# Second layer of a two-layer MoE kernel: first product as seven block products, with five block sums on VectorE

## The diff under test

Layer two takes tiles of 512 tokens and pairs of hidden blocks. For a pair, `h` is a product of a 2 by 2 block matrix (two hidden blocks by two halves of the 512 inputs) with another (two halves of the inputs by two halves of 256 tokens). It is made from seven block products instead of eight; the sums of weight blocks and of input blocks are made ahead on GpSimd during layer one and stored to HBM. Some of the products are added up in PSUM by TensorE itself; the rest takes one ScalarE copy (`keep_p1`) and five additions of 128 by 256 elements on VectorE (`make_u2`, `make_u3`, `make_c22`, `make_c21`, `make_c12`). The polynomial and the quotient are worked on 512 columns at a time, in a slightly different form, still six ScalarE and seven VectorE operations a block.

```diff
+TILE_B = 512
+HALF_B = TILE_B // 2
+TILES_B = BATCH * SEQ // TILE_B
+STEPS_B = TILES_B * PAIRS
+UNITS_B = 2 * STEPS_B
+LAG_B = 5
+WEIGHTS_OF = {P1: A11, P6: S2, P2: A12, P7: S3, P5: S1, P4: A22, P3: S4}
...
+    UPPER, LOWER = (6, 4), (7, 5)
...
         @block.tensor
...
+            def product(n, i):
...
+                upper, lower = psum[:, UPPER[n % 2], :], psum[:, LOWER[n % 2], :]
+                to = {P1: upper[:, 0:HALF_B], P2: upper[:, 0:HALF_B], P5: upper[:, HALF_B:], P3: upper[:, HALF_B:],
+                      P6: lower[:, 0:HALF_B], P7: lower[:, 0:HALF_B], P4: lower[:, 0:HALF_B]}[i]
+                for k in range(2):
...
+                    nc.tensor.matmul(to, hi, high, start=(i in (P1, P6) and k == 0), stop=False, skip_group_check=True)
+                    nc.tensor.matmul(to, hi, low, start=False, stop=False, skip_group_check=True)
+                    last = nc.tensor.matmul(to, lo, high, start=False, stop=(k == 1), skip_group_check=True)
+                last.then_inc(product_ready[i], 1)
+
+            def step_b(n):
...
+                    pe.wait_ge(h_free, STEPS_A + 2 * n - 2)
+                product(n, P1)
+                gemm2_block(2 * n, 0)
+                gemm2_block(2 * n, 1)
+                product(n, P6)
+                pe.wait_ge(p1_ready, n + 1)
+                product(n, P2)
+                gemm2_block(2 * n, 2)
+                pe.wait_ge(u2_ready, n + 1)
+                product(n, P7)
+                product(n, P5)
+                gemm2_block(2 * n, 3)
+                gemm2_block(2 * n + 1, 0)
+                gemm2_block(2 * n + 1, 1)
+                pe.wait_ge(c22_ready, n + 1)
+                product(n, P4)
+                product(n, P3)
+                gemm2_block(2 * n + 1, 2)
+                gemm2_block(2 * n + 1, 3)
...
         @block.scalar
...
+            def magnitude(k):
+                if k % 2 == 0:
+                    act.wait_ge(c21_ready, k // 2 + 1)
+                else:
+                    act.wait_ge(c12_ready, k // 2 + 1)
+                act.wait_ge(quad_ready, k)
+                nc.scalar.activation(absh, psum[:, bank_of(k), :], ACT.Abs).then_inc(abs_ready, 1)
+
+            def linear(k):
+                act.wait_ge(abs_ready, k + 1)
...
+                nc.scalar.activation(quad[k % 2], absh, ACT.Identity, scale=cf[:, 7:8], bias=cf[:, 6:7]
+                                     ).then_inc(linear_ready, 1)
...
+            def keep_p1(n):
+                act.wait_ge(product_ready[P1], n + 1)
+                act.wait_ge(c21_ready, n)
...
+                nc.scalar.copy(p1_kept, psum[:, UPPER[n % 2], 0:HALF_B]).then_inc(p1_ready, 1)
...
+            def step_b(n):                            # the order, with k = 2 * n - 2
+                    magnitude(k)
+                    linear(k)
+                    keep_p1(n)
+                    cubic(k)
+                    round_g(k - 2)
+                    root(k)
+                    square(k)
+                    magnitude(k + 1)
+                    linear(k + 1)
+                    cubic(k + 1)
+                    round_g(k - 1)
+                    root(k + 1)
+                    square(k + 1)
...
         @block.vector
...
+            def quadratic(k):
+                dve.wait_ge(linear_ready, k + 1)
+                nc.vector.tensor_tensor(quad[k % 2], quad[k % 2], absh, ALU.mult).then_inc(quad_ready, 1)
...
+            def low(k):
+                dve.wait_ge(g_hi_ready, STEPS_A + k + 1)
+                nc.vector.tensor_tensor(g2_lo[:, k % G_SLOTS, :], gact, g2_hi[:, k % G_SLOTS, :].bitcast(F32),
+                                        ALU.subtract).then_inc(g_lo_ready, 1)
...
+            def make_u2(n):
+                dve.wait_ge(product_ready[P6], n + 1)
+                dve.wait_ge(p1_ready, n + 1)
+                dve.wait_ge(c12_ready, n)
+                nc.vector.tensor_tensor(u2_kept, psum[:, LOWER[n % 2], 0:HALF_B], p1_kept, ALU.add).then_inc(u2_ready, 1)
...
+            def make_c21(n):
+                lower = psum[:, LOWER[n % 2], 0:HALF_B]
+                dve.wait_ge(product_ready[P4], n + 1)
+                nc.vector.tensor_tensor(lower, lower, p1_kept, ALU.add).then_inc(c21_ready, 1)
...
+            def step_b(n):                            # the order, with k = 2 * n - 2
+                    quadratic(k)
+                    correct(k - 1)
+                    low(k - 2)
+                    horner_first(k)
+                    make_u2(n)
+                    invert(k - 1)
+                    horner_second(k)
+                    activate(k - 1)
+                    quadratic(k + 1)
+                    correct(k)
+                    low(k - 1)
+                    make_u3(n)
+                    make_c22(n)
+                    horner_first(k + 1)
+                    invert(k)
+                    horner_second(k + 1)
+                    activate(k)
+                    make_c21(n)
+                    make_c12(n)
```

More of the change, by code:

```diff
@@ L195, in build @@
     g_used = S("g_used")
-    squares_ready = S("squares_ready")
+    y_ready = S("y_ready")
+    y_saved = S("y_saved")
+    y_summed = S("y_summed")
+    y_high_ready = S("y_high_ready")
+    y_split = S("y_split")
+    y_stored = [S(f"y_stored{j}") for j in range(2)]
+    product_ready = [S(f"product{i}_ready") for i in range(PRODUCTS)]
+    p1_ready = S("p1_ready")
+    u2_ready = S("u2_ready")
+    u3_ready = S("u3_ready")
+    c21_ready = S("c21_ready")
+    c22_ready = S("c22_ready")
+    c12_ready = S("c12_ready")
+    abs_ready = S("abs_ready")
+    linear_ready = S("linear_ready")
+    cubic_ready = S("cubic_ready")
     quad_ready = S("quad_ready")
@@ L200, in build, with w_at, stretches, y_stores @@
     seed_ready = S("seed_ready")
-    cubic_ready = S("cubic_ready")
-    horner_ready = S("horner_ready")
     corr_ready = S("corr_ready")
     inv_ready = S("inv_ready")
+    horner_ready = S("horner_ready")
     gact_ready = S("gact_ready")
-    y_ready = S("y_ready")
-    yh_saved = S("yh_saved")
-    yl_saved = S("yl_saved")
     o_ready = S("o_ready")
     o_saved = S("o_saved")
+    def w_at(f, half, low):
+        return w[:, f, 2 * half + low, :]
+    def stretches(t):
+        found, col = [], HALF * t
+        while col < HALF * (t + 1):
+            n = min(HALF * (t + 1), (col // HALF_B + 1) * HALF_B) - col
+            found.append((col // HALF_B, col % HALF_B, col - HALF * t, n))
+            col += n
+        return found
+    def y_stores(slot, count):
+        return 16 * sum(len(stretches(k // COMBOS)) for k in range(count) if k % 2 == slot)
+    def out_rows(m, j):
+        found, col, end = [], HALF_B * m + P * (j % 2), HALF_B * m + P * (j % 2) + P
+        begin = col
+        while col < end:
+            n = min(end, (col // HALF + 1) * HALF) - col
+            found.append((TILE * (col // HALF) + HALF * (j // 2) + col % HALF, col - begin, n))
+            col += n
+        return found
+    def out_stores(j, count):
+        return 16 * sum(len(out_rows(m, j)) for m in range(count))
+    def hidden_of(k):
+        return (k // 2) % PAIRS + (PAIRS if k % 2 == 0 else 0)
+    def bank_of(k):
+        return (LOWER if k % 2 == 0 else UPPER)[(k // 2) % 2]
     def half_of(st, j):
@@ new lines, in keep_first, with keep_second, store_y @@
+            def keep_first(b):
+                for k in range(4):
+                    store_piece(b, k)
+                if b + 1 < PAIRS:
+                    load_raw2(b + 1, 0)
+                    load_raw2(b + 1, 1)
+            def keep_second(b):
+                for k in (4, 5):
+                    store_piece(b, k)
+                if b + 1 < PAIRS:
+                    load_raw2(b + 1, 2)
+                    load_raw2(b + 1, 3)
+            def store_y(t):
+                for i in range(COMBOS):
+                    c, slot = Y_ORDER[i], (COMBOS * t + i) % 2
+                    sp.wait_ge(y_split, COMBOS * t + i + 1)
+                    for m, col, begin, n in stretches(t):
+                        sp.dma_start(x2_in[m, c, :, :, col:col + n],
+                                     y_parts[:, slot, :, :, begin:begin + n].rearrange("p l k n -> p (l k) n").bitcast(F32)
+                                     ).then_inc(y_stored[slot], 16)
@@ new lines, in load_out, with next_out, store_out @@
+            def load_out(k):
+                q, f = k % W_SLOTS, hidden_of(k)
+                for low in (0, 1):
+                    sp.dma_start(w_pairs[2 * q + low][:, 2 * IN_W:].bitcast(F32), w2_out[f, :, low, :]
+                                 ).then_inc(w2_out_loaded[q], 16)
+            def next_out(k):
+                if W_SLOTS <= k < UNITS_B:
+                    sp.wait_ge(g_used, STEPS_A + k - W_SLOTS + 1)
+                    load_out(k)
+            def store_out(m):
+                for j in range(OUT_BLOCKS):
+                    sp.wait_ge(o_saved, OUT_BLOCKS * m + j + 1)
+                    for row, begin, n in out_rows(m, j):
```

(177 more changed lines are left out.)

627 lines of the change are left out of this document (301 added, 326 removed).

## The computation

```python
x = _attn_ref(q, k, v, mem_k, mem_v)      # chunked attention, -> 3072 tokens x 512
# first layer, d_ff = 2048
h = x @ w_in                              # 512 -> 2048
g = np.maximum(0.01 * h, h)
x = g @ w_out                             # 2048 -> 512
# second layer, weights of its own
h = x @ w_in                              # 512 -> 2048: "the first product"
P = a[0] + a[1] * h + a[2] * h**2 + a[3] * h**3
Q = 1.0 + np.abs(b[0]) * np.abs(h) + np.abs(b[1]) * h**2
g = P / (Q + 1e-06)
out = g @ w_out                           # 2048 -> 512: "the second product"
```

## Baseline

| | |
|---|---|
| time, median of two runs | 1139.82 us |
| the profiled execution: time, span | 1138.88 us, 1138.8 us |
| TensorE busy (matmuls) | 1127.4 us, 99% |
| VectorE busy | 787.5 us, 69% |
| ScalarE busy | 588.8 us, 52% |
| GpSimd busy | 128.9 us, 11% |
| chain of work that ended last | 96% TensorE, 2% VectorE |
| 597 to 1127 us (layer two alone): VectorE, ScalarE busy | 457.1 us, 378.0 us of 530 us |
| granted TensorE clock, mean | 1.000 |

### Its profile

One profiled execution on the slowest core, in us unless ns is written; L12 is line 12 of the kernel. 1 busy time (PEld: TensorE's weight loads), 2 busy tenths in 40 slices (PEclk: granted clock), 3 DMA queues, 4 the chain that ended last, 5 costly groups with the idle time before them and its releaser, 6 DMA issues.

```text
span 1138.8 us, 23082 instructions
## 1 busy us (share of the span) xinstructions
PE 1127.4 (99%) x8881; PEld 1057.3 (93%) x8881; DVE 787.5 (69%) x1514; ACT 588.8 (52%) x1424; POOL 128.9 (11%) x130
## 2 busy tenths in 40 slices
PE   7999999999999999999999999999999999999998
PEld 6999999999999999999999999999999999999997
DVE  5665555655556655554228888888888888888887
ACT  4323333333343333333227677676777667776766
POOL 3991221111211111000000000000000000000000
PEclk9999999999999999999999999999999999999999
DMA  7662525335352254300975020020202002020000
GB/s 267 194 210 82 208 92 185 103 108 190 139 186 103 78 188 171 140 2 1 346 257 209 1 84 1 1 84 1 84 1 81 3 1 84 1 84 1 28 1 28
DMA packets 43017, 114.78 MB, mean 101 GB/s; under 512 B 4896, under 2 KB 5024, under 8 KB 42912
## 3 DMA queue, kind: packets, MB, share of 16 engines
q1 hardware_dynamic: 42912, 113.33, 28.5%
HBM read 77.66 MB, written 35.65 MB: 100 GB/s over the span
## 4 chain that ended last, share of the span: by engine, by line
PE 96%; DVE 2%; DMA 1%; ACT 1%; issue 1%; SPq 0%
PE psum L588 15%; PE psum L586 15%; PE psum L587 15%; PE psum L603 8%; PE psum L627 8%; PE psum L628 8%; PE psum L626 8%; PE psum L604 8%; PE psum L605 8%; PE psum L545 1%; PE psum L509 1%; DMA spare<-groups_in 1%; DVE g_lo L1053 0%; DVE scratch L1050 0%; ACT g_hi L805 0%
## 5 line engine op out<-in xcount | busy, mean ns | idle before, releaser
L586 PE MATMUL psum<-x_hi,w_hi 128*128 128x384 f32 x1016 | 340.8, 335 | 0.5 <-DVE scratch L1050 0.3
L588 PE MATMUL psum<-x_hi,w_lo 128*128 128x384 f32 x1016 | 341.2, 336 | 0.0
L587 PE MATMUL psum<-x_lo,w_hi 128*128 128x384 f32 x1016 | 340.3, 335 | 0.0
L586 PEld LDWEIGHTS psum<-x_hi,w_hi 128*128 128x128 f32 x1016 | 190.8, 188 | 6.7 <-issue 1.1
L587 PEld LDWEIGHTS psum<-x_lo,w_hi 128*128 128x128 f32 x1016 | 190.7, 188 | 5.4
L1050 DVE TENSOR_TENSOR scratch<-psum,scratch 128x384 f32<-128x384 f32 x128 | 71.3, 557 | 176.3 <-ACT scratch L799 174.8
L588 PEld LDWEIGHTS psum<-x_hi,w_lo 128*128 128x128 f32 x1016 | 190.6, 188 | 0.0
L603 PE MATMUL psum<-g_hi,w_hi 128*128 128x384 f32 x512 | 176.1, 344 | 0.0
L604 PE MATMUL psum<-g_lo,w_hi 128*128 128x384 f32 x512 | 171.2, 334 | 0.0
L605 PE MATMUL psum<-g_hi,w_lo 128*128 128x384 f32 x512 | 171.1, 334 | 0.0
L799 ACT ACTIVATE scratch<-psum 128x384 f32<-128x384 f32 x128 | 63.8, 498 | 180.2 <-PE psum L588 174.5
(11 more groups left out here) (95 smaller groups left out, 1488.2 us busy)
## 6 DMA issues: line engine op xcount, KB each, us to landing
scratch<-groups_in SPq DMA_DIRECT2D x23, 768.0 KB, 6.6
raw<-weights_in SPq DMA_DIRECT2D x64, 256.0 KB, 4.3
scratch<-groups_in SPq DMA_DIRECT2D x23, 512.0 KB, 5.1
w_hi_scratch<-w_high SPq DMA_DIRECT2D x32, 256.0 KB, 4.5
w_lo_scratch<-raw SPq DMA_DIRECT2D x32, 256.0 KB, 5.2
w_hi<-w_hi_scratch SPq DMA_DIRECT2D x32, 256.0 KB, 3.7
w_lo<-w_lo_scratch SPq DMA_DIRECT2D x32, 256.0 KB, 4.3
x_hi_scratch<-x_hi SPq DMA_DIRECT2D x8, 768.0 KB, 3.3
```

What stands on the lines that cost most here:

```text
L586: nc.tensor.matmul(bank, hi, x_hi[:, b, k, :], start=(k == 0), stop=False)
L587: nc.tensor.matmul(bank, hi, x_lo[:, b, k, :], start=False, stop=False)
L588: last = nc.tensor.matmul(bank, lo, x_hi[:, b, k, :], start=False, stop=(k == KT - 1))
```

## Timing with the edit

New time over old: 1.0621, so slower.

After the change the kernel takes 1210.82 us (median of two runs, 1209.39 and 1212.25) against 1139.82 us: 6.2% slower, ratio 1.0621 with a 95% interval of 1.059 to 1.0652. The profiled execution spans 1210.5 us against 1138.8 us, 71.7 us more.

A forecast was written before the change was run, and what follows sets the result against it. Layer two, bound by TensorE before, was to be set by VectorE's queue and waits at 11.8 us a step: 48 x (11.8 - 11.0) = +38 us, plus about 6 us, gives 1139.8 + 44 = 1184 us, range 1150 to 1210.

The forecast's parts named there:

- the mechanism in layer two's steps: Layer two: VectorE, with its in-order waits, sets a step at 11.8 us; TensorE, needing 10.35 us, waits for it.
- the release of a bank: Layer two's step: one of three places, with P7 and P4, where TensorE waits for VectorE; no separate size given.
- TensorE's cost: Layer two: a 256-column matmul costs about 0.115 us, so TensorE's need per step falls from 11.0 to 10.35 us.
- The rival: Layer two: 256-column matmuls cost 0.17 us, TensorE needs 12.7 us a step, about 1220 us; no chance of its own.
- VectorE's work: Layer two: VectorE's operations take 10.3 us a step before any wait, as much as TensorE.
- At the head of the step: Layer two: VectorE idles about 0.9 us while the quadratic awaits two dependent ScalarE operations on h.
- The later wait, for a rounding: Layer two's step: the low part on VectorE waits about 0.4 us for a rounding queued behind copy and cubic.
- the extra time of dependent sums: Layer two's step: dependent sums back to back on VectorE add 0.1 to 0.2 us.
- the last term of the sum: Outside the 48 steps' sum: about 6 us for longer fill, drain and output copies that delay ScalarE.
- The other side: Layer two: VectorE's waits vanish, TensorE sets 10.4 us a step, about 1115 us; faster by over 2% had chance 0.10.

## Looking back

### Why the prediction was wrong

It forecast 1184 us (1150 to 1210) and slower by over 2%; the kernel took 1210.82 us. The direction held, and so did the mechanism in layer two's steps; the size was off: 44 us forecast, 71 us measured.

**The main cause.** In layer two a step (two hidden blocks, 512 tokens) is set by VectorE's queue, which works in order and waits for ScalarE, and no longer by TensorE: it takes 12.03 us where the same work took 11.12 us before, though TensorE needs only 10.5 us. Over 48 steps that is 43.7 of the 71.7 us by which the profiled execution became longer. The forecast said so, and the runs showed it. TensorE waits for VectorE's sums as forecast (0.85 us a step for the one ahead of P4, less ahead of P7), but not for the release of a bank. With the same operations in another order, so that older work fills VectorE's waits, the kernel took 1161.65 us, 49 us less, more than those steps had lost. With a third of the matmuls of the seven products left out it took 1212.1 us, no less than with all of them.

**TensorE's cost.** A 256-column matmul was taken at 0.115 us and measured 0.119 us. The rival, that it costs the 0.17 us of a 384-column one and the kernel takes about 1220 us, fell: its time is close to the measured one by luck, for a reason that is not there. Weight loads stay hidden: after a wait two of them start 0.11 us apart (902.59 and 902.70 us), less than the 0.119 us of a matmul. The Trainium skill, page "TensorE: Matmul & The Clock Gate", section "LDWEIGHTS (loading the stationary operand)", gives columns / 1.2 in ns for a load, as an estimate 107 ns for 128 columns; the trace agrees with 0.11 us.

**VectorE's work.** Forecast 10.3 us a step, measured 10.36 us without the waits. The five sums cost 5 x 0.34 = 1.7 us. The new form of the polynomial paid for part of them: its 14 operations on 512 columns come to 10 x 0.60 + 4 x 0.66 = 8.6 us, where the kernel before needed 8/3 x (3 x 0.46 + 4 x 0.53) = 9.3 us for the same columns, in smaller pieces and with four operations of seven, not two, that read a coefficient.

**The waits, term by term.** At the head of the step 0.9 us were forecast and 1.26 us measured. The linear operation of the quadratic on ScalarE took 0.82 us, not 0.7 us: its scale and its bias are both read from a column, while a squaring of as many columns, from SBUF too but without either, took 0.63 us. The Trainium skill, page "ScalarE: Activation LUTs", section "What ACT_TABLE_LOAD costs", puts about 93 ns on each such operand; the 0.82 against 0.63 us here agree with that. Most of the other 0.24 us is handing over: the absolute value starts 0.46 us behind the start of the block sum (909.56 to 910.02 us), not after the 0.33 us at which sums follow each other, and from it to the linear operation and on to the quadratic two more gaps of 0.03 us are left. The later wait, for a rounding, was forecast at 0.4 us and measured 0.23 us; the extra time of dependent sums was forecast at 0.1 to 0.2 us and measured 0.18 us. The step came to 12.03 instead of 11.8 us; as the step before was 11.12 us rather than the 11.0 us of the sum, 48 steps cost 44 us where 38 us were forecast. So these terms came out 6 us short in all.

**The step that failed is the last term of the sum**, "about 6 us for a longer fill, drain and output copies", to which everything outside the steady step was put. It measured 28 us: 6.5 us in the first three steps, 2.3 us in the steps that copy the output, about 7 us left over for filling and draining, and 12.1 us in layer one, which the sum did not hold at all. The change gives GpSimd the sums and splits of the second layer's weights and input (busy 308 us instead of 129 us), most of them while layer one runs; VectorE's operations with two SBUF inputs became 13 to 43% longer there, a small one with a single SBUF input nearly twice as long, and TensorE waited 9.6 us for transpositions queued behind them. With the work on the input cut to a few columns on GpSimd, and all transfers kept, layer two started at 595.9 us instead of 605.4 us (593.3 us before) and the kernel took 1197.19 us, while a step still took 12.03 us. So 13.6 of the 28 us are shown to come from GpSimd's work on the input, in layer one and in the first steps of layer two; the rest is read from the starts in the traces, and its cause was not tested. The prediction spoke of GpSimd nowhere, though the change gave it this work in plain sight.

**The other side**, that the waits vanish and the time falls to 1115 us, was not as near as its wording made it: with the waits filled by older work, and three of the five sums cut to 8 columns besides, the step stayed at 10.86 us and the time at 1160.85 us, since a loop of dependent operations through ScalarE and VectorE is as long as that in its timelines. Only with GpSimd relieved as well did the kernel come near the one before (1144.52 us, 0.4% above it). What the seven products would gain without that loop was not tried.

### What to carry to other kernels

When TensorE's work is cut in a step where another engine is busy 86% of the time, cost that engine's queue in its order, operation by operation, with the operations of other engines on which it waits: here the waits of about 1.5 us a step decided, and putting older work in front of the waiting operation took 49 us back. Work moved "ahead" to an idle engine is not free: look at what it slows in the stage where it now runs (GpSimd's work on the input cost 13.6 us here, most of it in layer one). An operation that stands under a wait can be cut without any gain: of three sums cut short, with the order left as it was, only two shortened the step (12.03 to 11.51 us).

### What the runs showed of the hardware

- GpSimd slows VectorE by kind of operation: with more work on GpSimd, VectorE's operations with two SBUF inputs went from 637 to 720, from 793 to 959 and from 692 to 988 ns on average (one, begun 0.16 us behind a GpSimd operation, took 990 ns), and a small addition of a constant with one SBUF input (128x8) from 285 to 549 ns; transpositions of 32x256 with one SBUF input stayed at 436 ns, operations with one of two inputs in PSUM at 557 ns. The Trainium skill, page "SBUF — State Buffer", section "Who interferes with whom", says that a VectorE instruction with two SBUF inputs contends with a GpSimd instruction that reads SBUF, and that one with at most one SBUF input does not, outside modes that use both ports, into which it says a `tensor_scalar` can enter. The trace agrees with the first, and with the second for the transpositions and for the operations that read PSUM; the small addition is a `tensor_scalar`, and no run here shows in which mode it ran.
- After an idle stretch of 4.6 us in the second step of layer two, TensorE's 256-column matmuls came 0.21 us apart instead of 0.119 us for about 4 us: the granted clock was at the lower of its two levels (1.2 instead of 2.4 GHz), and its mean from 620 to 640 us was 0.73. This is part of the 6.5 us that the first three steps lost. With GpSimd's work on the input cut, a wait of 4.1 us came about 10 us earlier and the clock fell behind it too: the mean was 0.83 from 610 to 630 us.
